# Attention, two mixtures of experts: a shorter and reordered head on TensorE, and ScalarE's first weight split moved

## The edit

On TensorE the 32 dummies that stood ahead of the transposes of the cumulated gates now stand behind them, ahead of the wait for `cum_col`; behind that wait 16 dummies remain of 44. On ScalarE the first pair's weight piece, which was split in two halves in the pair's first and second steps, is split whole in its third step.

```diff
@@ ScalarE, split_first @@
                 pl, at = unit(n)
+                if isinstance(it, int) and it * PAIR_UNITS + n < NT:
+                    if at == 2:
+                        act.wait_ge(stage_full[0], 16)
+                        sc.activation(w_hi[0][:, 0:PIECE], stage[0], ACT.Copy).then_inc(m["hi_done"], 1)
+                    return
                 if at not in (0, 1):
                     return
@@ TensorE @@
-            keep_clock(32)
             pe.wait_ge(m["cum_ready"], 1)
             for i in range(NT):
                 R = ROWS[i]
...
             last.then_inc(m["cumT_done"], 1)
 
             pe.wait_ge(m["pads_zeroed"], PADS)
+            keep_clock(32)
             pe.wait_ge(m["cum_col_ready"], 2)
-            keep_clock(44)
+            keep_clock(16)
```

## What the kernel has to compute

```python
s_pos = np.maximum(s, 0.0)
cum = np.cumsum(s_pos, axis=-1)
bias = -(cum[:, :, :, None] - cum[:, :, None, :])
scores = np.where(causal, -1000000000.0, scores + np.minimum(bias, 0.0))
scores = scores - np.max(scores, axis=-1, keepdims=True)
attn = np.exp(scores)
```

## Baseline

| | |
|---|---|
| time, median of 3 | 689.32 us |
| time of the profiled execution | 690.2 us |
| its span | 688.3 us |
| TensorE busy | 663.3 us (96%) |
| VectorE busy | 450.5 us (65%) |
| ScalarE busy | 301.9 us (44%) |
| GpSimd busy | 294.0 us (43%) |
| TensorE's share of the chain that ended last | 92% |
| mean granted clock of TensorE | 0.985 |

### Profiler output for the unedited kernel

How to read it: one execution, slowest core, us unless ns; L and a number is a source line. 1 busy time by engine, 2 the same in 40 slices (tenths; PEclk the granted TensorE clock), 3 DMA queues, 4 the chain that set the end, 5 groups by cost and what they waited for, 6 DMA issues and landing times.

```text
span 688.3 us, 12491 instructions
## 1 busy us (share of the span) xinstructions
PE 663.3 (96%) x4576; PEld 598.4 (87%) x4577; DVE 450.5 (65%) x1051; ACT 301.9 (44%) x704; POOL 294.0 (43%) x314
## 2 busy tenths in 40 slices
PE   5999999789999999999999999999999999999996
PEld 5777777679999999999889989988998899899885
DVE  3677777737888888759466556646655665566463
ACT  2788887235778776625133123313322331333120
POOL 4788878162221222134242453255235424532515
PEclk9899999889999999999999999999999999999998
DMA  6635506258777776621010110011011101110003
GB/s 209 233 104 190 181 22 204 101 172 259 244 249 252 227 237 219 212 65 31 30 34 29 62 62 31 31 62 62 15 48 62 36 27 61 62 32 1 1 0 138
DMA packets 30089, 73.97 MB, mean 107 GB/s; under 512 B 5584, under 2 KB 5584, under 8 KB 30032
## 3 DMA queue, kind: packets, MB, share of 16 engines
q1 hardware_dynamic: 28128, 66.84, 29.7%
q0 software_dynamic: 1584, 5.15, 2.0%
q10 hardware_dynamic: 320, 1.22, 0.5%
HBM read 65.64 MB, written 7.55 MB: 106 GB/s over the span
## 4 chain that ended last, share of the span: by engine, by line
PE 92%; POOL 2%; DVE 2%; DMA 1%; issue 1%; ACT 1%; SPq 0%; DVEq 0%; ACTq 0%
PE wide L1579 28%; PE bank L1549 17%; PE bank L1428 7%; PE wide L1442 6%; PE wide L1549 6%; PE bank L1365 4%; PE bank L1349 4%; PE wide L1317 3%; PE bank L1430 3%; PE wide L1444 3%; PE bank L1503 2%; PE bank L1332 2%; PE wide L1503 1%; PE bank L1291 1%; DMA stages<-in_moe_w 1%
## 5 line engine op out<-in xcount | busy, mean ns | idle before, releaser
L1269 DVE SCALAR_TENSOR_TENSOR acc<-wide,p,acc 128x512 f32<-128x512 f32 x135 | 101.4, 751 | 72.6 <-PE wide L1579 72.6
L578 POOL TENSOR_TENSOR bias<-cum_bc,cum_col 64x64 f32<-64x64 f32 (+4 forms) x80 | 60.9, 770 | 24.6 <-ACT probs L725 19.7
L653 POOL TENSOR_TENSOR wr1l<-stages,wr1h 128x1024 fp32r<-128x1024 f32 x8 | 19.2, 2400 | 103.4 <-ACT wr1h L802 103.4
L653 POOL TENSOR_TENSOR wr0l<-stages,wr0h 128x1024 fp32r<-128x1024 f32 x7 | 16.8, 2401 | 101.2 <-ACT wr0h L802 101.2
L965 DVE CUSTOM_DVE_ANT_0 bias<-wide,bias 64x64 f32<-64x64 f32 (+4 forms) x80 | 37.2, 485 | 31.6 <-PE wide L1322 20.7
L1579 PE MATMUL wide<-wr0h,hT0l 128*128 128x512 f32 x144 | 56.1, 390 | 0.0
L1579 PE MATMUL wide<-wr0h,hT0h 128*128 128x512 f32 x144 | 56.1, 389 | 0.0
L1579 PE MATMUL wide<-wr1h,hT1h 128*128 128x512 f32 x144 | 56.1, 389 | 0.0
L1579 PE MATMUL wide<-wr1h,hT1l 128*128 128x512 f32 x144 | 56.1, 389 | 0.0
L1579 PE MATMUL wide<-wr0l,hT0h 128*128 128x512 f32 x144 | 56.0, 389 | 0.0
L1579 PE MATMUL wide<-wr1l,hT1h 128*128 128x512 f32 x144 | 56.0, 389 | 0.0
(11 more groups left out here) (305 smaller groups left out, 2113.1 us busy)
## 6 DMA issues: line engine op xcount, KB each, us to landing
stages<-in_moe_w SPq DMA_DIRECT2D x96, 512.0 KB, 4.2
cum_bc<-cum_dram SPq DMA_DIRECT2D x6, 576.0 KB, 8.1
x_rows<-x_slots SPq DMA_DIRECT2D x7, 384.0 KB, 4.1
v_nat<-in_v SPq DMA_DIRECT2D x8, 320.0 KB, 3.0
q_raw<-in_q SPq DMA_DIRECT2D x8, 288.0 KB, 4.1
k_raw<-in_k SPq DMA_DIRECT2D x8, 288.0 KB, 4.7
cum_bc<-cum_dram ACTq DMA_DIRECT2D x2, 576.0 KB, 4.8
x_dram<-x_nat SPq DMA_DIRECT2D x1, 1024.0 KB, 5.7
```

What stands on the lines that cost most here:

```text
L578: g.tensor_tensor(bias[u % BIASES][0:R, 0:K], cum_bc[0:R, it % 2 * (4 * S) + (2 * pl + hh) * S:][:, 0:K], cum_col[0:R, i, it * 4 + (2 * pl ...
L653: g.tensor_tensor(wr[r % 2][1][:, W2AT:ROUND_W], stage[slot], wr[r % 2][0][:, W2AT:ROUND_W].bitcast(F32), ALU.subtract).then_inc(m["w2_lo" ...
L1269: ins = ve.scalar_tensor_tensor(out=acc[:, t, :], in0=y, scalar=p_, in1=acc[:, t, :], op0=ALU.mult, op1=ALU.add)
```

## On the chip

The edit hardly moved the run time (-0.3%).

The changed kernel took 686.9 us (median of 20 executions, 685.88 to 690.15) against 688.99 us for the kernel before, timed beside it (20 executions, 687.2 to 690.76): a ratio of 0.997, with a 95% interval of 0.996 to 0.998. That is 2.1 us; the forecast gain was 2.9 us.

The account below looks back on a forecast made before the run. Where the change acts, TensorE was taken to be held by its own order of work, not data. 689.3 less 3.3 for earlier first scores plus 0.4 for losses gave 686.4 us, expected between 684.0 and 688.9 us.

Parts of the forecast that it names:

- The head's gain: At attention's start on TensorE: transposes first and 48 dummies let first scores start near 12.3 us, 3.3 us earlier.
- The late k: ScalarE's first step: k of the second pair, its transfer not moved, lands at 15.1 us; ScalarE may stand about 1 us.
- The move of ScalarE's weight split: ScalarE's first two steps: taking out two half splits of 0.6 us each gives back part of the loss.
- the 0.4 us counted for losses: Term of the sum for ScalarE's stand at the late k, after the part given back; counted as 0.3 to 0.5 us.
- The clock: In the head: one low stretch again, of the same length and cost, coming after TensorE's thin stretch.
- thin stretch: Stretch with TensorE only half busy, before the clock's fall at about 18.7 us; expected 3.3 us earlier after the change.
- the up to 3.4 us that were named: Further gain, up to 3.4 us, if the head's low clock stretch is missed.
- its way to a slower kernel: Fewer dummies halve the clock for two further 6.8 us stretches, each costing up to 3.4 us; about 691.8 us; slower: 0.06.
- The carry to the end: Later stages, paced by TensorE or by transfers its progress releases, should carry the head's shift to the end.

## Afterwards

### Why the forecast was close, and where it was wrong

The forecast was 686.4 us and the measured time 686.9 us; as a gain, 2.9 us forecast and 2.1 us measured against the kernel before timed beside it. The main cause of the gain is that attention's first scores start 3.4 to 4.5 us earlier, since the transposes and copies of the cumulated gates hide behind 48 dummy matmuls (their results are read by nobody) and 28 of the 76 dummies are gone, and that ScalarE no longer needs the first weight piece in its first step. It takes both parts: with TensorE's part alone the kernel took 688.96 us, a ratio to the kernel before of 0.9995, and with ScalarE's part alone 688.83 us, 0.9997, neither distinct from none; both together gave 0.997. That the total came so close is in part luck: the loss was put too small, and in the profiled execution the head's gain was too.

**The head's gain** was forecast as 3.3 us, with scores at 12.3 us by 105 ns for each dummy. Right in its mechanism, small in size for the profiled execution, where they started at 11.12 us, as the 48 dummies took 4.29 us, 89 ns each. Other kernels with the same 48 dummies took 4.9 to 5.3 us for them and started the scores at 11.7 to 12.2 us, close to the forecast. The number of dummies counts: with 76 of them in the new order the kernel took 688.66 us and no gain was left in the time (0.9998). A kernel with 48 dummies in the old order was not run, so what the order gives by itself is not shown.

**The late k.** ScalarE was forecast to stand about 1 us for the second pair's k, with 0.3 to 0.5 us of the gain lost. The wait came, at 1.6 us: k landed at 14.4 us, sooner than the 15.1 forecast, but ScalarE was there at 12.9 and not at 14.0. It was not what bound: with ScalarE's work on the second pair's q put one step later, TensorE's wait behind it shrank from 1.6 to 0.28 us and the kernel stood at 0.9971, the same as with the wait.

**The move of ScalarE's weight split** to the third step was the step that failed. ScalarE makes the high part of each weight piece and GpSimd the low part from it. I counted only what ScalarE is spared, 0.6 us in each of two steps, as a part given back. The size of what it spares is larger: without the move ScalarE stands 2.7 us for the weight piece that lands at 17.5 us, and TensorE 3.6 us behind it. And it has a price that I left out: the high part is ready later, GpSimd waits 2.4 us for it in place of 0.5 with biases queued behind it, and TensorE stands 1.0 us at the second pair's scores. With GpSimd's low part of that piece put later as well, TensorE's wait went and the kernel took 685.81 us, a ratio of 0.9947. So the 0.4 us counted for losses was too small: 1.6 us by the ratios, 1.1 us by the medians, of what the head won went there.

**The clock** was forecast as one low stretch of the same length, behind a thin stretch of TensorE's work. Not borne out as a rule: the low stretch between 14 and 26 us was 6.8 us long in the profiled execution before and 3.4 us in the changed one. In the six other kernels that were profiled it was 6.8 us in three and absent in three. It varies, and single traces cannot say what the change does to it on average. The two stretches that the forecast named for it, 18.0 to 18.4 and 19.2 to 20.0 us, do not show TensorE half busy: it was busy for the whole of both. The thin stretch is an earlier one, and it does not decide alone. The first row is of the kernel before, where the clock fell at 18.7 us; the second is of the kernel with ScalarE's part alone, just as thin (TensorE busy 0.58 of 1.00 us in both), and its clock stayed at 1.00 for the whole head:

```profile
16.50:17.50 1.00, 0.58 (x7) 0.51 (x8) 0.26 (x4) 0.94 (x5) 0.42 (x1) 1.00 0.95 235
16.26:17.26 1.00, 0.58 (x7) 0.50 (x8) 0.26 (x4) 0.93 (x5) 0.41 (x1) 1.00 1.07 299
```

Nor did a missing low stretch bring the up to 3.4 us that were named: that second kernel reached the 16 value matmuls behind the second pair's first scores at 30.41 us, against 30.46 in the execution before with 6.8 us at the low level, as TensorE stood 0.7 and 1.0 us there behind GpSimd's late biases. The forecast also took the clock as full through the dummies, by the records; at 105 ns each they ran at the slow pace (last section). And its way to a slower kernel was priced at 691.8 us, which is not the sum of its terms: 689.3 - 2.9 + 6.8 is 693.2 us at their full size. It did not come: up to 150 us the changed kernel's profiled execution had three low stretches, 13.6 us in all, where the one before had two with 17.0 us.

**The carry to the end** was right. From those 16 value matmuls on, the rest of the span was 657.1 to 657.8 us in seven of the eight profiled executions, whatever the head; in the eighth, the slowest execution of the kernel with GpSimd's low part later, it was 658.8.

Open: why seven of the twelve executions with 76 dummies in the new order took 687.85 to 690.79 us, where the profiled one took 687.25 and reached those matmuls 2.2 us ahead of the kernel before. How much of the executions' spread is the clock is known in part. Of 35 executions of the kernel before, timed beside four of the other kernels, the 19 with a mean granted clock of 0.989 or more had a median of 688.69 us and the 16 below that 690.42, 1.7 us apart. The changed kernel's 20 executions show no such order: the six at 0.989 or more had a median of 687.6 us, the others 686.9.

### What to carry to other kernels

When work is moved to a later place on one engine, follow its product: ask who takes it next and what stands behind that in the taker's list, not only what the mover is spared. Bringing a head forward is worth only as much as the transfers let through that did not move with it; list for each of the first steps what it needs and when that lands. Once a wait is removed, look at whether a later one on another engine absorbs it before a gain is counted.

### What the runs showed of the hardware

The granted clock of the records stood at 1.00 from the start, yet the dummies' pace says otherwise. Two stretches of the changed kernel, the dummies' line alone (length, TensorE busy and count, weight loads busy and count, granted clock, DMA share, GB/s):

```profile
7.90:8.90 1.00, 1.00 (x12) 1.00 (x10) 1.00 0.99 226
10.10:11.10 1.00, 1.00 (x20) 0.92 (x17) 1.00 0.56 221
```

Both stretches read 1.00, but 10 weight loads fill the 1.00 us of the first and 17 the 0.92 us of the second: 100 ns and 54 ns each. A ratio of nearly two is that of the two levels, so TensorE was at 1.2 GHz through the first dummies and at 2.4 GHz from about 10 us on. The 48 dummies took 4.29 us here and 4.93 to 5.28 us in the three other kernels that had them unbroken; 5.28 us is 110 ns each, so in that execution all of them ran at the slow pace. The moment of the rise differs between executions. In the kernel before, whose dummies were broken by 1.1 us of transposes and waiting, they still ran at the slow pace between 13 and 14 us:

```profile
13.00:14.00 1.00, 1.00 (x12) 1.00 (x11) 1.00 0.79 215
```

So a granted clock ahead of the first fall should be checked against the pace of equal matmuls.

The Trainium skill, "TensorE: Matmul & The Clock Gate", section "Wait — 56ns, not 53.3ns?", gives 106.7 ns from start to start at 128 columns for the cold array and 55.6 ns for the warm one; by that page, the 105 ns a dummy in the kernel before is the cold pace, and the trace's 54 ns are close to the warm one.
